# Half-array pairs for the small fp32 products of the attention, and another order of the experts' products

**Trace summary.** One profiled execution on the slowest core, in us unless ns is written; L12 is line 12 of the kernel. 1 busy time (PEld: TensorE's weight loads), 2 busy tenths in 40 slices (PEclk: granted clock), 3 DMA queues, 4 the chain that ended last, 5 costly groups with the idle time before them and its releaser, 6 DMA issues.

```text
span 942.1 us, 17516 instructions
## 1 busy us (share of the span) xinstructions
PE 910.0 (97%) x5644; PEld 870.6 (92%) x5645; DVE 444.4 (47%) x997; ACT 303.6 (32%) x622; POOL 425.4 (45%) x453
## 2 busy tenths in 40 slices
PE   7999999998999998999999999998999999999995
PEld 7999999997999998899999999998799989899994
DVE  5454535545435445544544544248457366375100
ACT  1242223222223223222222322351444454445451
POOL 4344514514434433441641641325557465655553
PEclk7559999999999999999999999999999999999998
DMA  9413212211211220221211211024534344344110
GB/s 286 143 51 102 65 38 68 65 31 45 71 56 42 65 63 29 63 63 34 73 49 48 74 42 43 17 68 131 172 109 151 124 129 148 110 135 155 59 41 20
DMA packets 72557, 77.16 MB, mean 82 GB/s; under 512 B 5336, under 2 KB 69792, under 8 KB 72496
## 3 DMA queue, kind: packets, MB, share of 16 engines
q1 hardware_dynamic: 59776, 55.86, 19.2%
q10 hardware_dynamic: 8784, 9.26, 3.3%
q0 software_dynamic: 3936, 11.23, 3.2%
HBM read 65.11 MB, written 12.01 MB: 82 GB/s over the span
## 4 chain that ended last, share of the span: by engine, by line
PE 88%; issue 4%; DVE 3%; POOL 2%; ACT 1%; DMA 1%; POOLq 0%; DVEq 0%; ACTq 0%; SPq 0%
PE ps L1230 30%; PE ps L1247 14%; PE ps L1349 13%; PE ps L1335 11%; PE ps L1175 5%; PE ps L1163 3%; PE ps L1356 2%; PE ps L1186 2%; PE ps L1179 2%; PE ps L1200 1%; PE ps L1269 1%; PE ps L1317 1%; PE ps L1194 1%; PE ps L1301 1%; DVE kT L863 1%
## 5 line engine op out<-in xcount | busy, mean ns | idle before, releaser
L1230 PE MATMUL ps<-x_groups,weights 128*128 128x384 f32 x1728 | 318.0, 339 | 5.2 <-issue 5.2
L1230 PEld LDWEIGHTS ps<-x_groups,weights 128*128 128x128 f32 x1728 | 300.2, 189 | 8.0 <-issue 5.6
L557 POOL TENSOR_TENSOR hT<-gate,hT 128x384 fp32r<-128x384 f32 x96 | 103.2, 1077 | 180.7 <-ACT hT L695 180.7
L1247 PE MATMUL ps<-weights,hT 128*128 128x392 f32 x864 | 160.3, 344 | 0.0
L1247 PEld LDWEIGHTS ps<-weights,hT 128*128 128x128 f32 x864 | 152.6, 188 | 0.0
L1349 PE MATMUL ps<-weights,hT 128*128 x672 | 125.3, 341 | 4.2 <-POOL hT L647 4.1
L1335 PE MATMUL ps<-weights,x_groups 128*128 (+1 forms) x504 | 121.8, 395 | 1.8 <-POOL x_groups L625 1.6
L1349 PEld LDWEIGHTS ps<-weights,hT 128*128 128x128 f32 x672 | 116.9, 190 | 5.1 <-issue 5.1
L1003 DVE TENSOR_TENSOR gate<-ps,gate 128x384 f32<-128x384 f32 x96 | 53.5, 557 | 143.2 <-PE ps L1230 137.5
L1335 PEld LDWEIGHTS ps<-weights,x_groups 128*128 128x128 f32 x504 | 92.6, 188 | 20.1 <-issue 2.3
L989 DVE CAST weights<-staged 128x768 fp32r<-128x768 f32 x56 | 52.4, 936 | 90.1 <-PE ps L1335 53.6
(11 more groups left out here) (177 smaller groups left out, 1060.5 us busy)
## 6 DMA issues: line engine op xcount, KB each, us to landing
staged<-in_moe_w SPq DMA_DIRECT2D x60, 384.0 KB, 3.3
r_in<-routed ACTq DMA_DIRECT2D x30, 192.5 KB, 2.4
rk_raw<-in_rt SPq DMA_DIRECT2D x21, 256.0 KB, 3.0
rk_raw<-in_kt SPq DMA_DIRECT2D x21, 256.0 KB, 3.8
r_in<-in_r SPq DMA_DIRECT2D x21, 192.0 KB, 2.4
k_in<-in_k SPq DMA_DIRECT2D x21, 192.0 KB, 2.5
v_in<-in_v SPq DMA_DIRECT2D x21, 192.0 KB, 2.4
first_raw<-in_moe_w_out SPq DMA_DIRECT2D x6, 384.0 KB, 11.5
```

The costliest lines, as they stand in the source:

```text
L557: g.tensor_tensor(hT_lo[:, f, :], gate[:, f % 2, :], hT_hi[:, f, :].bitcast(F32), ALU.subtract).then_inc(hlo_ready, 1)
L1230: ins = te.matmul(ps[:, bank[f % 2], 0:GT], wt[:, c, fs], x[:, half, c, :], start=(c == 0 and m == 0), stop=(c == KC - 1 and m == 2))
L1247: ins = te.matmul(ps[:, BX2[i], 0:XW], h[:, f, ts], wt[:, f, :], start=(f == 0 and m == 0), stop=(f == FC - 1 and m == 2))
```

**Starting point.**

| | us |
|---|---|
| median of three runs | 946.24 |
| lowest, highest | 935.59, 947.97 |
| the profiled execution | 943.88 |
| its span, first to last instruction | 942.1 |
| PE (TensorE matmul) busy | 910.0 |
| DVE (VectorE) busy | 444.4 |
| POOL (GpSimd) busy | 425.4 |
| ACT (ScalarE) busy | 303.6 |

**Reference program.**

```python
for t in range(S):
    cur = np.einsum('bhd,bhe->bhde', u[None] * kt, vt)
    y[:, :, t] = np.einsum('bhd,bhde->bhe', rt, state + cur)
    state = w[None, :, :, None] * state + np.einsum('bhd,bhe->bhde', kt, vt)
...
gate = 1.0 / (1.0 + np.exp(-(x @ w_gate)))          # first MoE layer: 384 -> 1536 -> 384
x = (gate * (x @ w_val)) @ w_out
...
expert_idx = np.argmax(logits, axis=1)               # second: one of 8 experts for each token
h = np.maximum(x[mask] @ w1[e], 0.0)                 # 384 -> 1024
out[mask] = gate_w[mask, None] * (h @ w2[e])         # 1024 -> 384
```

**Modification.** Five edits, all in TensorE's program but for two small ones:

1. In stage 2 each product of A with v, and of rT with Z, is issued as two, for output partitions 0 to 63 and 64 to 127 (64 stationary columns each), one right behind the other, into the same bank. k_tok times v is issued head by head, even heads on the lower half and odd on the upper, so that bank BA holds 192 columns instead of 384. VectorE reads Z's update from there.
2. `logit_columns` is split in the same way.
3. In `hidden` the products of ex_hi come first for each half of the hidden layer, then those of ex_lo; it waits for exhi_ready, a new semaphore that ScalarE raises after ex_hi, and for exlo_ready only ahead of the first low product.
4. In `output` all products of eh_hi come first, behind ehf_ready, then all of eh_lo, behind ehlo_ready.
5. The filler in halves becomes one in quarters of the array: 32 products 48 wide and 16 products 128 wide.

```diff
@@ -175,6 +175,7 @@
 
         BG, BV, BX, BA, BB, BC = (0, 2), (1, 3), 4, 5, 6, 7
         BX2 = (BX, BV[0], BX)
+        HALVES = (slice(0, HP), slice(HP, P))
 
         BH, BT, BO, BI = (0, 1), 2, 4, 5
 
@@ -257,7 +258,7 @@
         ehi_step = sem("ehi_step")
         rows_in = sem("rows_in")
         rows_turned = sem("rows_turned")
-        exf_ready = sem("exf_ready")
+        exhi_ready, exf_ready = sem("exhi_ready"), sem("exf_ready")
         exlo_ready = sem("exlo_ready")
         eh_psum = sem("eh_psum")
         relu_ready = sem("relu_ready")
@@ -770,7 +771,7 @@
             def rows_out_of_psum(j):
                 act.wait_ge(rows_turned, j + 1)
                 src = ps[:, BI, 0:DM].rearrange("p (c t) -> p c t", c=KC)
-                s_.copy(ex_hi, src)
+                s_.copy(ex_hi, src).then_inc(exhi_ready, 1)
                 s_.copy(x_f, src).then_inc(exf_ready, 1)
 
             def slot(j, first=False):
@@ -881,8 +882,8 @@
 
                         dve.wait_ge(z_psum, b * (TPB - 1) + (c + 1))
                         for two in range(2):
-                            q = slice(HP * two, HP * (two + 1))
-                            kv = ps[q, BA, 0:PAIRS * 2 * D].rearrange("p (q x) -> p q x", q=PAIRS)[:, :, D * two:D * (two + 1)]
+                            q = HALVES[two]
+                            kv = ps[q, BA, 0:PAIRS * D].rearrange("p (q x) -> p q x", q=PAIRS)
                             if c == 0:
                                 ins = ve.tensor_copy(Z[q, :, two, :], kv)
                             else:
@@ -1172,21 +1173,21 @@
                     for h in (*range(0, H, 2), *range(1, H, 2)):
                         if h == 1:
                             pe.wait_ge(masked_odd, T + 1)
-                        ins = te.matmul(ps[:, BC, h * D:(h + 1) * D], A[:, h, :], v_t[:, h, :],
-                                        start=(h == 0), stop=(h == H - 1 and c == 0), skip_group_check=True)
+                        for part in HALVES:
+                            ins = te.matmul(ps[part, BC, h * D:(h + 1) * D], A[:, h, part], v_t[:, h, :],
+                                            start=(h == 0), stop=(h == H - 1 and c == 0), skip_group_check=True)
                     if c > 0:
                         for q in range(PAIRS):
-                            ins = te.matmul(ps[:, BC, 2 * q * D:2 * (q + 1) * D], rT[:, q, :],
-                                            Z[:, q, :, :].rearrange("p a d -> p (a d)"),
-                                            start=False, stop=(q == PAIRS - 1), skip_group_check=True)
+                            for part in HALVES:
+                                ins = te.matmul(ps[part, BC, 2 * q * D:2 * (q + 1) * D], rT[:, q, part],
+                                                Z[:, q, :, :].rearrange("p a d -> p (a d)"),
+                                                start=False, stop=(q == PAIRS - 1), skip_group_check=True)
                     ins.then_inc(y_psum, 1)
                     pe.wait_ge(k_tok_ready, T + 1)
                     if c < TPB - 1:
-                        for q in range(PAIRS):
-                            ins = te.matmul(ps[:, BA, q * 2 * D:(q + 1) * 2 * D],
-                                            k_tok[:, 2 * q:2 * q + 2, :].rearrange("p h d -> p (h d)"),
-                                            v_t[:, 2 * q:2 * q + 2, :].rearrange("p h d -> p (h d)"),
-                                            start=True, stop=True)
+                        for h in range(H):
+                            ins = te.matmul(ps[HALVES[h % 2], BA, h // 2 * D:(h // 2 + 1) * D], k_tok[:, h, :],
+                                            v_t[:, h, :], start=True, stop=True)
                         ins.then_inc(z_psum, 1)
                 elif stage == 3:
                     pe.wait_ge(y_ready, T + 1)
@@ -1197,8 +1198,9 @@
             def logit_columns(c):
                 pe.wait_ge(wo_copied, c + 1)
                 for q in range(KC):
-                    ins = te.matmul(ps[:, BX, c * E:(c + 1) * E], gate[:, c % 2, q * P:(q + 1) * P],
-                                    enT[:, q, :], start=(q == 0), stop=(q == KC - 1))
+                    for part in HALVES:
+                        ins = te.matmul(ps[part, BX, c * E:(c + 1) * E], gate[:, c % 2, q * P:(q + 1) * P][:, part],
+                                        enT[:, q, :], start=(q == 0), stop=(q == KC - 1))
                 ins.then_inc(wo_logit, 1)
 
             def rank(G, i, ahead):
@@ -1268,14 +1270,12 @@
                 for _ in range(n):
                     te.matmul(ps[:, bank, 2 * P:3 * P], ident[:, :], ident[:, :], start=True, stop=True)
 
-            def keep_clock_halves(n):
-
-                for rows, wide in ((None, D), (HP, D), (HP, HP)):
-                    for i in range(n):
-                        low = slice(HP * (i % 2), HP * (i % 2) + HP)
-                        k_rows = slice(0, P) if rows is None else slice(HP * (1 - i % 2), HP * (2 - i % 2))
-                        te.matmul(ps[low, BT + i % 2, 2 * P:2 * P + wide], ident[k_rows, 0:HP], ident[k_rows, 0:wide],
-                                  start=True, stop=True)
+            def keep_clock_quarters(n, wide):
+
+                for i in range(n):
+                    across, down = i % 2, (i // 2 + i) % 2
+                    te.matmul(ps[HALVES[across], BT + down, 2 * P:2 * P + wide], ident[HALVES[down], 0:HP],
+                              ident[HALVES[down], 0:wide], start=True, stop=True)
 
             pe.wait_ge(consts, 3)
             keep_clock(BC, 9)
@@ -1328,10 +1328,12 @@
                 need = 1 if first else pe.value_load(at(slot_need, j), min_val=1, max_val=E)
                 buf = 0 if first else pe.value_load(at(slot_buf, j), min_val=0, max_val=EW)
                 pe.wait_ge(w1_ready, need)
-                pe.wait_ge(exlo_ready, j + 1)
+                pe.wait_ge(exhi_ready, j + 1)
                 for q in range(2):
-                    for c in range(KC):
-                        for m, (x, o) in enumerate(((ex_hi, E_1H), (ex_hi, E_1L), (ex_lo, E_1H))):
+                    for m, (x, o) in enumerate(((ex_hi, E_1H), (ex_hi, E_1L), (ex_lo, E_1H))):
+                        if q == 0 and m == 2:
+                            pe.wait_ge(exlo_ready, j + 1)
+                        for c in range(KC):
                             ins = te.matmul(ps[:, BH[q], :], x[:, c, :],
                                             columns(buf, o + c * EF + q * 512, 512),
                                             start=(c == 0 and m == 0), stop=(c == KC - 1 and m == 2))
@@ -1342,12 +1344,14 @@
                 buf = pe.value_load(at(slot_buf, j), min_val=0, max_val=EW)
                 pe.wait_ge(o_copied, j + 1)
                 pe.wait_ge(w2_ready, need)
-                for c in range(EC):
-                    if c % (EC // 2) == 0:
-                        pe.wait_ge(ehlo_ready, j * 2 + (c // (EC // 2) + 1))
-                    for m, (h, o) in enumerate(((eh_hi, E_2H), (eh_hi, E_2L), (eh_lo, E_2H))):
-                        ins = te.matmul(ps[:, BO, 0:DM], h[:, c, :], columns(buf, o + c * DM, DM),
-                                        start=(c == 0 and m == 0), stop=(c == EC - 1 and m == 2))
+                for part, ready in (((eh_hi, E_2H), (eh_hi, E_2L)), ehf_ready), (((eh_lo, E_2H),), ehlo_ready):
+                    for c in range(EC):
+                        if c % (EC // 2) == 0:
+                            pe.wait_ge(ready, j * 2 + (c // (EC // 2) + 1))
+                        for m, (h, o) in enumerate(part):
+                            ins = te.matmul(ps[:, BO, 0:DM], h[:, c, :], columns(buf, o + c * DM, DM),
+                                            start=(ready is ehf_ready and c == 0 and m == 0),
+                                            stop=(ready is ehlo_ready and c == EC - 1))
                 ins.then_inc(slot_done, 1)
 
             def turn_hidden(j):
@@ -1367,7 +1371,8 @@
                     pe.wait_ge(plan, 4)
 
             keep_clock(BT, 12)
-            keep_clock_halves(16)
+            keep_clock_quarters(32, D)
+            keep_clock_quarters(16, P)
             keep_clock(BT, 8)
             turn_rows(0)
             keep_clock(BT, 14)
```

**Outcome.** Faster: a run takes 4.0% less time than it did.

The changed kernel takes 904.3 us (901.98 to 905.48, 4 runs) against 941.3 us for the kernel before in the same comparison: a ratio of 0.960, 95% interval 0.952 to 0.969. The forecast was 913 with a range of 897 to 926. Set against the profiled execution of before, 943.88 us, the profiled one of after, 905.48 us, is 38.4 us shorter, where the sum had said 30.8. In the timings that follow, runs more than 1.5% above the fastest of the same kernel (up to 949.7 us for the kernel before, one of 927.4 for the halves in the dense stage) are slow ones and are left out.

A forecast was written before the change was run, and what follows sets the result against it. The prediction took TensorE's own instruction stream as the bound: 19.7 us from the dense stage, 5.3 prologue and 5.8 experts sum to 30.8, taking the profiled execution from 943.88 to 913 us, range 897 to 926.

The forecast's parts named there:

- the prices: Stage 2, dense stage: half records at 29 ns (L1175, L1186) and 40 ns (L1179); a middle tile's products sum to 2.03 us.
- The change of shape: Stage 2: entering and leaving the halves' array shape costs 0.4 us a pair of changes, bounds 0.2 and 0.8.
- the prologue: Tiles 0 to 2 and logit columns at half clock: stage 2 saves 6.2 us, logits lose 0.9, net 5.3.
- Rival A: Prologue: a denser stream gets the clock granted earlier; 10 to 17 us more would go, 896 to 903; chance 0.19.
- slot 1: Experts: high products run first during the 1.63 us idle for POOL's low part, gaining 1.3 us.
- the filler: Quarter-array filler, 96 records as before, ahead of a 1.4 us DMA wait: costs nothing, up to 1 us if overrunning.
- the short waits: Experts' output products: two short waits of L1349, 0.7 us, vanish because sixteen high products stand ahead of the first low one.
- the last output: End of the experts: starts at 926.0 instead of 928.33, at full clock, and ends 3.8 us sooner.
- A few like them: TensorE's waits, called a short list: 4.1 us before the experts' output products, 1.4 us for a DMA, and similar ones.
- B: Halves do not overlap when both write one PSUM bank: about 57 ns a record, +25 us, 969 us; chance 0.05.
- C: Changing shape costs double, 0.8 us (928 us), or L1179 takes 80 ns a record (927 us); in full, chance 0.10.
- D: Another engine takes the dense stage's gain; 923 us if half of 19.7 is lost; chance 0.14 with part of C.

**Why the prediction came out as it did.**

**Right: TensorE is the bound, and the load of 128 columns is the price.** 110 and 113 ns a record for 48 and 96 streamed columns at full width, and 60 and 31 ns for 64 stationary columns, say so.

**Right, a little high: the prices.** L1175's successor was put at 29 ns, it takes 30; L1179's at 40, it takes 42; L1186's at 29, it takes 35 with the way out in it. The change of shape was the term that was mis-sized: 0.4 us a stage. The trace shows 0.09 on entry and about 0.1 on exit, the lower bound of 0.2. That makes 1.21 us a middle tile instead of 1.06, and 21.9 us for the stretch instead of 19.7. The 0.15 for the exit had been read off the chain of waits (3.33 against 3.18), and it isn't in the starts: the same two groups take 3.24 (249.11 to 252.35) and 3.23 us (255.84 to 259.07).

**Wrong in size: the prologue.** The step said 5.3 us at an unchanged half clock. The halves in three tiles alone are worth 8.1 us. The sum took one execution's clock for the kernel's: the PEclk line of the page read as a property of the code was one draw of several. Of the 14 us between the two profiles, some 6 are that draw. Rival A, the clock rising, had been given 0.19, and its mean rose indeed, from 0.50 to 0.79 in five traces at full width to 0.80 to 0.82 in seven of the eight with halves and fillers, the eighth at 0.74. But it is not what sets the new length, since without fillers half clock gives the same. The step "ScalarE, VectorE and POOL have idle time, so I let the gain through" is the one that failed next: VectorE had 20 idle microseconds in those 36 while TensorE ran at half clock, and at the new speed it has 4 to 5.

**Wrong: slot 1, and the filler.** The 1.3 us for slot 1 rested on one row of 1.63 us whose length was POOL's, and 0.65 came of it. 1.0 us of idle time stays there; that it is the loading of the slot's registers, which the step named at some tenths, no run tested. The filler was costed at nothing, or 1 us if it overran the landing; it was 1.1 us shorter, and the clock's fall ahead of slot 0 cost 1.6.

**Right, but masked: the short waits.** From slot 1 to the last transposes before and after differ by 0.1 us, since what the new output order saves (0.7 to 3.1 us where the steady intervals are alike) went against steady intervals that were 0.06 us longer, 1.5 us over the slots.

**Right: the last output.** 3.3 us for 3.8. It started half a microsecond later than the copy of h_f allowed, and at full clock as said.

**The waits.** "A few like them" left out the longest, the 8.7 us in the dense stage, twice as much as any that the prediction works on. They cost the forecast nothing, since they did not change.

**The rivals.** B (one bank serializes) is refuted by 31 ns in one bank and two. C is refuted by the entry's 0.09 us and L1182's 42 ns. D is refuted for the dense stage, where tiles repeat without a wait, and holds for the prologue.

**The sum.** The three errors, +2.2, +8.7 and -3.3, make the 7.6 us between 30.8 and 38.4. Against the medians, 913 missed 904 by 9, partly because 943.88 was itself 6 to 7 us above the later medians of before. With that draw taken out little is left: the last set has 936.8 and 903.7, 33.1 us apart, 2.3 more than the sum. That closeness is in part luck, since the prologue and the dense stage gave more than forecast (8.1 for 5.3, 21.9 for 19.7) and the experts less (2.5 for 5.8).

**What to carry to other kernels.**

Small fp32 products can be split into pieces of 64 stationary columns and issued as neighbours on different halves of the array: 31 ns each against 60 on one half and 110 at full width. Unpaired, the halves won nothing in a last tile (2.67 us against 2.60) and little in a middle one (3.13 against 3.49, paired 2.20). Before crediting a stage with a gain, ask how busy the helpers will be at the new speed, and take several traces of a stage whose clock is at half before using it as a baseline. Where helpers set the pace a filler buys no time: in this prologue it held the clock at 0.82 instead of 0.56, and the kernel took 903.7 instead of 902.9 us.

**What the runs showed of the hardware that was not expected.**

- Column halves overlap with all 128 rows in use and in one bank (31 ns), and the price does not change from 8 to 48 streamed columns; at 96 it is 44 ns.
- The same prologue code, in four traces, was granted 0.50, 0.74, 0.74 and 0.79 of the clock, and it ended between 60 and 69 us. No run says what decides it.
- Slots of identical work repeat every 9.47 to 9.49 us in two kernels and every 9.53 in the others, whether the order of the products is old (9.47 to 9.49 before, 9.53 with the dense halves alone) or new (9.53 after, 9.47 with the logits at full width). Over 26 slots that is over 1 us. Only the changed kernel was traced twice (9.53 both times), so it stays open whether it hangs on the build or on the execution.
